# Experts' inner rows turned by VectorE and four SBUF-to-SBUF transfers in place of TensorE transposes

## The diff under test

For slots 2 to 38 the hidden rows no longer pass TensorE. ScalarE and VectorE write the ReLU to `hs` as before; VectorE turns it in blocks of 32x32 into `turned`; SyncE issues four transfers of 128 KB, one for each group of 32 partitions, that lay it out in `spread` over 128 partitions, with runs of 1 KB; `dh` and `dl` are then read from `spread`. The inner dimension comes out in another order inside each 128, so the rows of w2 are laid out in that order on the host. Slots 0, 1 and the last keep the transposes on TensorE, and write the ReLU with a stride so that the order is the same. The diff:

```diff
--- before.py
+++ after.py
@@ -172,6 +172,34 @@
 
         hs = cen
         yb = x2
+
+
+        turned = sb("turned", [P, FF], f32)
+        spread = sb("spread", [P, FF], f32)
+
+        def grouped(k0):
+
+            return spread[:, :].rearrange("p (g k t) -> p g k t", g=4, k=KF)[:, :, k0:k0 + 4, :]
+
+        def by_group(x):
+
+            return x.rearrange("p k (g t) -> p g k t", g=4)
+
+        def strips(x):
+
+            return x.rearrange("p (k j f) -> p k j f", k=4, j=4)
+
+        def interleaved(x):
+
+            return x.rearrange("p (k f j) -> p k j f", k=4, j=4)
+
+        def on_array(s, last=False):
+
+            return last or isinstance(s, int) and s < TABLED
+
+        def moved(s):
+
+            return s - TABLED + 1
         xg = [prob[:, :, :].rearrange("p h t -> p (h t)"), xg1[:, :]]
         xg_second = stage[:, 1, 0, :]
 
@@ -239,6 +267,7 @@
         tx_tp, tx_hi, tx_lo, m1, h0_ev, h1_ev = sems("tx_tp tx_hi tx_lo m1 h0_ev h1_ev")
         g0_tp, g1_tp, g0_hi, g1_hi, g0_lo, g1_lo = sems("g0_tp g1_tp g0_hi g1_hi g0_lo g1_lo")
         y_ev, y_half = sems("y_ev y_half")
+        turned_d, spread_in = sems("turned_d spread_in")
         out_st = [sem(f"out_st{i}") for i in range(4)]
 
         block = ctx.enter_context(nc.Block())
@@ -430,8 +459,17 @@
                 to = stage[:, bass.ds(p % RING, 1), :, :].rearrange("p o l n -> p (o l n)")
                 sp.dma_start(to, experts[bass.ds(row, P), :]).then_inc(done, 16)
 
+            def spread_hidden(s):
+
+                wait_alone(sp, turned_d, moved(s), passed)
+                wait_alone(sp, g1_lo, s, passed)
+                for g in range(4):
+                    sp.dma_start(spread[:, g * (FF // 4):(g + 1) * (FF // 4)], turned[g * 32:(g + 1) * 32, :]).then_inc(spread_in, 16)
+
             def slot(c, u, has):
                 s = c * 4 + u
+                if has(0) and not final(has):
+                    spread_hidden(s)
                 if has(0):
                     lo = bound(sp, i_load, s - TABLED, RING)
                     hi = bound(sp, i_load, s - TABLED + 1, RING)
@@ -771,7 +809,7 @@
                     i.then_inc(mm2_done, 1)
                 if final(has):
                     hidden_half(s, 1)
-                elif has(0):
+                elif has(0) and on_array(s):
                     hidden(s)
             slot_steps(pe, slot, 1)
 
@@ -915,20 +953,34 @@
                 act.wait_ge(tx_tp, s + 1)
                 copy(xh[:, :, :], quad(S_ps), tx_hi)
 
-            def relu(s):
+            def relu(s, last=False):
 
                 act.wait_ge(m1, s + 1)
-                act.activation(hs[:, 0:HALF], H_ps[:, 0:HALF], ACT.Relu).then_inc(h0_ev, 1)
-
-            def hidden_low(s):
-
-                act.wait_ge(g0_tp, s + 1)
-                copy(dh[:, 0:4, :], quad(X_ps), g0_hi)
-
-            def hidden_up(s):
-
-                act.wait_ge(g1_tp, s + 1)
-                copy(dh[:, 4:8, :], quad(T1), g1_hi)
+                if on_array(s, last):
+                    if last:
+                        act.wait_ge(turned_d, moved(s) - 1)
+                    act.activation(interleaved(hs[:, 0:HALF]), strips(H_ps[:, 0:HALF]), ACT.Relu).then_inc(h0_ev, 1)
+                else:
+                    at_least(act, turned_d, moved(s) - 1)
+                    act.activation(hs[:, 0:HALF], H_ps[:, 0:HALF], ACT.Relu).then_inc(h0_ev, 1)
+
+            def hidden_low(s, last=False):
+
+                if on_array(s, last):
+                    act.wait_ge(g0_tp, TABLED + 1 if last else s + 1)
+                    copy(dh[:, 0:4, :], quad(X_ps), g0_hi)
+                else:
+                    act.wait_ge(spread_in, moved(s) * 64)
+                    copy(by_group(dh[:, 0:4, :]), grouped(0), g0_hi)
+
+            def hidden_up(s, last=False):
+
+                if on_array(s, last):
+                    act.wait_ge(g1_tp, TABLED + 1 if last else s + 1)
+                    copy(dh[:, 4:8, :], quad(T1), g1_hi)
+                else:
+                    act.wait_ge(spread_in, moved(s) * 64)
+                    copy(by_group(dh[:, 4:8, :]), grouped(4), g1_hi)
 
             def hidden(s):
 
@@ -986,10 +1038,10 @@
                 s = c * 4 + u
                 if has(0):
                     hidden(s - 1)
-                    relu(s)
+                    relu(s, final(has))
                 else:
                     act.wait_ge(mm2_done, NT + s - 1)
-                    hidden_up(s - 1)
+                    hidden_up(s - 1, True)
                 if has(1):
                     rows(s + 1)
                 mid, end = piece_bounds(act, s, has)
@@ -997,7 +1049,7 @@
                     split_pieces(act, *mid, raw_in, 16, high)
                 if final(has):
                     act.wait_ge(y_half, 1)
-                    hidden_low(s)
+                    hidden_low(s, True)
                 if has(-1):
                     scaled(c, u, has)
                 if has(0) or has(1):
@@ -1226,21 +1278,44 @@
                 dve.wait_ge(tx_hi, s + 1)
                 less(xl[:, :, :], quad(S_ps), xh[:, :, :], tx_lo)
 
-            def relu(s):
+            def relu(s, last=False):
 
                 dve.wait_ge(m1, s + 1)
-                at_least(dve, g1_tp, s)
-                dve.tensor_scalar(hs[:, HALF:], H_ps[:, HALF:], 0.0, None, ALU.max).then_inc(h1_ev, 1)
-
-            def hidden_low(s):
+                if on_array(s, last):
+                    if not last:
+                        at_least(dve, g1_tp, s)
+                    else:
+                        dve.wait_ge(turned_d, moved(s) - 1)
+                    dve.tensor_scalar(interleaved(hs[:, HALF:]), strips(H_ps[:, HALF:]), 0.0, None, ALU.max).then_inc(h1_ev, 1)
+                else:
+                    dve.wait_ge(g1_tp, TABLED)
+                    at_least(dve, turned_d, moved(s) - 1)
+                    dve.tensor_scalar(hs[:, HALF:], H_ps[:, HALF:], 0.0, None, ALU.max).then_inc(h1_ev, 1)
+
+            def turn(s):
+
+                dve.wait_ge(h0_ev, s + 1)
+                dve.wait_ge(h1_ev, s + 1)
+                at_least(dve, spread_in, (moved(s) - 1) * 64)
+                dve.transpose(turned[:, :].rearrange("p (j k t) -> p k j t", j=4, k=KF), hs[:, :].rearrange("p (k j f) -> p k j f", k=KF, j=4)).then_inc(turned_d, 1)
+
+            def hidden_low(s, last=False):
 
                 dve.wait_ge(g0_hi, s + 1)
-                less(dl[:, 0:4, :], quad(X_ps), dh[:, 0:4, :], g0_lo)
-
-            def hidden_up(s):
+                if on_array(s, last):
+                    less(dl[:, 0:4, :], quad(X_ps), dh[:, 0:4, :], g0_lo)
+                else:
+                    dve.wait_ge(spread_in, moved(s) * 64)
+                    less(by_group(dl[:, 0:4, :]), grouped(0), by_group(dh[:, 0:4, :]), g0_lo)
+
+            def hidden_up(s, last=False):
 
                 dve.wait_ge(g1_hi, s + 1)
-                less(dl[:, 4:8, :], quad(T1), dh[:, 4:8, :], g1_lo)
+                if on_array(s, last):
+                    less(dl[:, 4:8, :], quad(T1), dh[:, 4:8, :], g1_lo)
+                else:
+                    dve.wait_ge(spread_in, moved(s) * 64)
+                    less(by_group(dl[:, 4:8, :]), grouped(4), by_group(dh[:, 4:8, :]), g1_lo)
 
             def hidden(s):
 
@@ -1355,10 +1430,12 @@
                 s = c * 4 + u
                 if has(0):
                     hidden(s - 1)
-                    relu(s)
+                    relu(s, final(has))
+                    if not final(has):
+                        turn(s)
                 else:
                     dve.wait_ge(mm2_done, NT + s - 1)
-                    hidden_up(s - 1)
+                    hidden_up(s - 1, True)
                 if has(1):
                     rows(s + 1)
 
@@ -1367,7 +1444,7 @@
                     split_pieces(dve, *mid, split_hi, 1, low)
                 if final(has):
                     dve.wait_ge(y_half, 1)
-                    hidden_low(s)
+                    hidden_low(s, True)
                 if has(0) or has(1):
                     split_pieces(dve, *end, split_hi, 1, low)
             slot_steps(dve, slot, TABLED)
...
-    second = inputs["moe2_w2"].reshape(NE, KD, 2, P, DM).transpose(0, 1, 3, 2, 4).reshape(NE, KD, P, FF)
+    second = inputs["moe2_w2"].reshape(NE, KD, 2, 4, P // 4, DM).transpose(0, 1, 4, 3, 2, 5).reshape(NE, KD, P, FF)
```

## The program it belongs to

```python
def _attn_ref(q, k, v):             # 8 x 8 heads, 576 rows in chunks of 64, head size 64
    scores = scale * np.matmul(q_c, k_c.transpose(0, 1, 2, 4, 3))
    scores = scores - np.max(scores, axis=-1, keepdims=True)
    attn = np.exp(scores)
    attn = attn / (np.sum(attn, axis=-1, keepdims=True) + 1e-09)
    out = np.matmul(attn, v_c)

def _moe_ref(x, w_in, w_out, g_ln): # 4608 x 512 -> 1024 -> 512
    h = x @ w_in
    ...
    ln = (solu - mu) / np.sqrt(var + 1e-06) * g_ln
    return (ln @ w_out).astype(np.float32)

def _moe2_ref(x, w_gate, w_output_gate, w1, w2):  # 8 experts, top 1
    logits = x @ w_gate
    e_idx = np.argmax(logits, axis=1)
    ...
    for e in range(E):
        mask = e_idx == e
        if not mask.any():
            continue
        h = np.maximum(x[mask] @ w1[e], 0.0)
        ye = h @ w2[e]
        out[mask] = gate_w[mask, None] * eom[mask, e, None] * ye
    return out.astype(np.float32)
```

## Where the time went without the edit

| | |
|---|---|
| median of 3 runs (lowest to highest) | 1028.43 us (1028.3 to 1028.86) |
| span of the profiled execution | 1027.2 us |
| TensorE busy, whole span | 1010.6 us (98%) |
| VectorE, ScalarE, GpSimd busy | 54%, 39%, 24% of the span |
| chain that ended last: TensorE, DMA | 94%, 2% |
| TensorE busy, 580 to 980 us | all but nothing of each 40 us |
| VectorE busy, 580 to 980 us | 12.77 to 18.66 us of each 40 |
| TensorE granted clock, 540 to 980 us | 1.00 |
| DMA engines' share, 580 to 620 and 900 to 940 us | 0.46 and 0.31 |

### Its profile

How to read it: one execution, slowest core, us unless ns; L and a number is a source line. 1 busy time by engine, 2 the same in 40 slices (tenths; PEclk the granted TensorE clock), 3 DMA queues, 4 the chain that set the end, 5 groups by cost and what they waited for, 6 DMA issues and landing times.

```text
span 1027.2 us, 24297 instructions
## 1 busy us (share of the span) xinstructions
PE 1010.6 (98%) x7343; PEld 839.0 (82%) x7344; DVE 551.4 (54%) x1143; ACT 396.3 (39%) x732; POOL 250.7 (24%) x457
## 2 busy tenths in 40 slices
PE   7999999999999999999999999999999999999997
PEld 5888888888888888888878888888888888888885
DVE  6886767677676767676547444233333432442521
ACT  6544443444443444434333334243343322432421
POOL 5681312112121212021323222212222222222211
PEclk9999999999999999999999999999999999999999
DMA  9352222222111222210014445233232431331110
GB/s 323 133 186 84 84 81 76 83 83 83 54 60 63 83 83 83 73 63 31 23 52 155 154 141 164 82 114 123 74 121 94 128 116 41 106 119 60 40 35 31
DMA packets 41602, 97.17 MB, mean 95 GB/s; under 512 B 8254, under 2 KB 8382, under 8 KB 41536
## 3 DMA queue, kind: packets, MB, share of 16 engines
q1 hardware_dynamic: 32000, 75.28, 22.1%
q0 software_dynamic: 9248, 20.70, 6.3%
q10 hardware_dynamic: 288, 0.27, 0.1%
HBM read 76.66 MB, written 20.60 MB: 95 GB/s over the span
## 4 chain that ended last, share of the span: by engine, by line
PE 94%; DMA 2%; issue 1%; DVE 1%; ACT 1%; SPq 0%; POOL 0%; POOLq 0%; ACTq 0%; DVEq 0%
PE H_ps L479 39%; PE Y_ps L479 39%; PE X L471 8%; PE S L471 3%; PE X L626 2%; PE S L610 2%; PE L_ps L597 1%; DMA stage<-in_moe_w_in 1%; PE L_ps L479 1%; DMA stage<-in_experts 0%; DMA xg<-x_rows,slot_rec 0%; POOL route_table L1463 0%; DMA route_table<-rec,posi 0%; DVE wx L1017 0%; ACT wx L803 0%
## 5 line engine op out<-in xcount | busy, mean ns | idle before, releaser
L479 PE MATMUL Y_ps<-wx,dh 128*128 128x512 f32 (+1 forms) x1184 | 375.9, 398 | 0.4 <-DVE dl L1017 0.4
L479 PE MATMUL H_ps<-wx,xh 128*128 (+1 forms) x960 | 262.8, 395 | 0.4 <-DVE xl L1017 0.2
L479 PEld LDWEIGHTS Y_ps<-wx,dh 128*128 128x128 f32 x1184 | 214.2, 188 | 41.1 <-DVE dl L1017 1.1
L479 PE MATMUL Y_ps<-wx,dl 128*128 128x512 f32 (+1 forms) x592 | 231.6, 391 | 0.0
L479 PEld LDWEIGHTS H_ps<-wx,xh 128*128 128x128 f32 x960 | 175.6, 188 | 34.6 <-issue 0.8
L479 PE MATMUL H_ps<-wx,xl 128*128 (+1 forms) x480 | 148.0, 390 | 0.0
L1017 DVE TENSOR_TENSOR dl<-X,dh 128x512 fp32r<-128x512 f32 x152 | 97.7, 684 | 90.4 <-ACT dh L785 89.9
L1017 DVE TENSOR_TENSOR wx<-stage,wx (+1 forms) x58 | 70.4, 1225 | 119.3 <-ACT wx L983 119.3
L479 PEld LDWEIGHTS Y_ps<-wx,dl 128*128 128x128 f32 x592 | 111.1, 188 | 24.6
L479 PEld LDWEIGHTS H_ps<-wx,xl 128*128 128x128 f32 x480 | 90.1, 188 | 19.1
L785 ACT ACTIVATE dh<-X 128x512 fp32r<-128x512 f32 x152 | 81.9, 592 | 10.5 <-PE X L471 6.1
(11 more groups left out here) (215 smaller groups left out, 1141.7 us busy)
## 6 DMA issues: line engine op xcount, KB each, us to landing
stage<-in_experts SPq DMA_DIRECT2D x64, 512.0 KB, 3.5
stage<-in_q SPq DMA_DIRECT2D x36, 256.0 KB, 3.8
stage<-in_v SPq DMA_DIRECT2D x36, 256.0 KB, 3.4
x_rows<-x SPq DMA_DIRECT2D x36, 256.0 KB, 2.5
stage<-in_k SPq DMA_DIRECT2D x35, 256.0 KB, 4.6
stage<-in_moe_w_out SPq DMA_DIRECT2D x4, 512.0 KB, 6.7
stage<-in_moe_w_in SPq DMA_DIRECT2D x3, 512.0 KB, 7.0
slot_rec<-route_table POOLq DMA_DIRECT2D x40, 2.0 KB, 2.5
```

What stands on the lines that cost most here:

```text
L479: i = pe.matmul(acc[:, c0:c0 + HALF], x[:, kk, :], w(part, kk * cols + c0), start=first and x is hi and part == 0, stop=last and x is lo)
```

## Measured

Run time went up by 0.95%.

The changed kernel took 1037.78 us (median of 4 runs, 1036.82 to 1040.8) against 1028.43 us before (four runs too, 1028.3 to 1028.86): a ratio of 1.0095, 95% interval 1.008 to 1.011. It is slower by 9.35 us, where 991 us was predicted.

The account below looks back on a forecast made before the run. TensorE was taken as the bound from 540 us on. Removing its transposes in 37 slots, 37 x 1.03 = 38 us, gave 1028.4 - 38 = 990 us; with 1 us allowed for late transfers, 991 us, between 988 and 1004.

Parts of the forecast that it names:

- TensorE is the bound, the eight transposes are on its path: From 540 us on TensorE waits only 0.4 us; eight hidden transposes per slot stand between Y_ps(s-1) and H_ps(s+1).
- 37 x 1.03 = 38 us: Slots 2 to 38 on TensorE: removing eight transposes of 1.03 us a slot saves 38 us, if transfers are in time.
- The block transpose costs 1.2 us and is off the path: VectorE's 128x1024 block transpose after the ReLU: estimated 1.2 us, from 0.69 us for 512 columns.
- The transfers land 6 to 7 us after the first product, over a microsecond before they are needed: Four 128 KB transfers take 3.5 to 4.5 us, landing 6 to 7 us after H_ps(s); ScalarE needs them near 8.
- In slots that split more pieces of weights the margin is used up, and SyncE comes to the transfers later, behind its loads: Slots splitting more weight pieces: the 0.7 us left before Y_ps(s) is used up; 1 us allowed in total.
- The way to the other side, transfers queueing behind the loads, 5 us late in most slots, 1045 us: SyncE waits out each 512 KB load; Y_ps waits some 2.5 us, 37 x 1.5 us net, about 1045 us; slower 0.06.

## Afterwards

### Why the prediction was wrong

The main cause of the 9.35 us is SyncE's program order. The transfers that replace TensorE's transposes were put into the instruction stream that loads the experts' weights, behind loads that wait for the landing of the one before. Ahead of the transfers of slot 2 stand the first eight loads; they kept SyncE until 572.8 us, 15.6 us after the rows of slot 2 had been turned. Behind them come four loads for slot 2 and four for slot 3: 4 x 4.6 us and about 2.8 us of transfers make 21 us from one set of transfers to the next, in slots that otherwise take 11.4. TensorE waited 12.6, 7.7 and 6.7 us for the turned rows of slots 2, 3 and 4, and these slots took 23.8, 22.3 and 20.9 us. With the loads as they were, and the same four transfers issued by ScalarE behind its first pieces of weights, the kernel took 1007.3 us. Issuing the same loads two at a time brought the kernel from 1037.8 to 1017.5 us and did nothing (1028.9 us) to the kernel without the change; with the pairs, and slots 2 to 5 left on TensorE besides, it took 1001.2 us.

Point by point:

- **TensorE is the bound, the eight transposes are on its path.** Right. Most slots from 10 on follow it, at 11.36 us a slot instead of 12.24.
- **37 x 1.03 = 38 us.** Mis-sized. The 1.03 us is the busy time of eight pipelined transposes from the first start to the last end, and the next product began 0.79 us after that first start (805.36 to 806.15). In sequence the slot became 0.88 us shorter, so the gross gain was 37 x 0.88 = 32.6 us, 5.5 us less. What counts is the distance between the starts of what stands before and behind.
- **The block transpose costs 1.2 us and is off the path.** Right: 1.25 us.
- **The transfers land 6 to 7 us after the first product, over a microsecond before they are needed.** Mis-sized, without a cost in quiet slots. They landed some 8.3 us after it, and ScalarE, which was to find them there, waited 1.59 us for them; in the slot shown they left behind a load, at 802.84 us, 1.2 us after the rows had been turned. `dl` was still done about 1 us before the second product began, so TensorE saw nothing of it.
- **"In slots that split more pieces of weights the margin is used up, and SyncE comes to the transfers later, behind its loads. I allow 1 us in total for that in the likeliest case."** This is the step that failed. The mechanism was named and its size was not worked out. It cost 27 us in three waits of TensorE. The numbers were there before: 3.5 us to land a load of 512 KB, and the wait for the landing in the loop that issues the next. In a slot of four loads this is an estimate of 10.5 us (three landings waited out, 3 x 3.5) before the issuing itself, against the 1 us or so by which the transfers could be late. Before the change the same backlog was invisible, because a ring of eight buffers lay between the loads and their use and TensorE waited 0.4 us.
- **The way to the other side, transfers queueing behind the loads, 5 us late in most slots, 1045 us.** It was the right mechanism in the wrong place: the transfers of three slots of 37 left 11 to 16 us after their rows were turned, not most slots by a little. Moving only the first set of transfers forward shows that it is SyncE's time as a sum: slot 2 won 11 us, slot 3 lost 7, slot 4 stayed near 21 us (20.7 against 20.9), and the kernel took 1039.4 us.

The account of the profiled executions, slot by slot: slots 2 to 4 took 31.3 us longer than before, slots 5 to 38 took 22.9 us less (34 x 0.88 = 29.9 us won, 7.0 us lost in single slots), slot 1 took 1.15 us longer, and what stands ahead of it and behind slot 38 0.2 us. That makes 9.8 us, by which the spans differ. Within it, TensorE's second products were busy for 8.0 us more in all (381.6 + 233.9 us against 375.9 + 231.6), most of it in slots 2 to 4: between 575 and 635 us the granted clock was 0.79 in the mean. How much of this reached the kernel's time is not shown, since SyncE set the pace there.

Two other explanations fell. It is not the load on the DMA engines: with the same bytes sent from ScalarE's queue behind its first pieces of weights the kernel took 1007.3 us, in the changed kernel the engines were busier (0.60) in a stretch without waits than in the bad one (0.45 to 0.48), and between 560 and 640 us they were no busier than in the kernel before (0.49 against 0.50), where TensorE did not wait. It is not the clock by itself: with TensorE kept busy through the waits the mean clock between 575 and 635 us rose from 0.79 to 0.89, the transfers left at the same times within 0.7 us, and the kernel took 1039.4 us.

What stays open: the small losses of single late slots, 7.0 us in all (13.3 us in slot 8, 12.4 in slot 18, 12.9 in slot 31), which were there with single loads and went with the paired ones. In the changed kernel the chain ahead of the second product of slot 31 runs through GpSimd's transfers, a scatter of finished rows of 5.3 us, the read of a slot's record of 3.9 and the gather of its rows of 3.6, one after another; with slots 2 to 4 left on TensorE and single loads the same three took 5.4, 4.1 and 5.7 us, and that slot 18.1 us. Why these were slower beside single loads was not tested.

### What to carry to other kernels

When an operation moves from a compute engine to transfers, look first at the program of the engine that issues them: add up, for the worst stage and not for the mean one, everything that stands before them, and count the landings that it waits for above all. A stream that ran far ahead of its users could afford such waits; a transfer that is needed within the same slot can't stand in it. The place within the program is worth as much as the queue: the same four transfers from ScalarE's queue gave 1052.6 us ahead of its first pieces of weights and 1007.3 us behind them.

### What the runs showed of the hardware

- The ReLU of the slots that stay on TensorE writes every fourth element of a row (steps of 16 bytes) in the changed kernel. That took ScalarE 1.09 us instead of 0.60 for 128x512, and VectorE 1.05 us instead of 0.69. The Trainium skill ("SBUF — State Buffer", Door 1: The DMA port swizzle) says that the memory has lines of 16 bytes and that an access which crosses to a new line pays; the rows agree. The same note calls a stride of up to 4 float32 free; the step of exactly 4 measured here was not. It stayed off the path, because in slots 0 and 1 the transposes that read it come a whole product later; in the last slot `dh` started 3.2 us after the ReLU in both kernels.
- A block transpose of 128x1024 float32 on VectorE took 1.25 us, and SyncE or ScalarE spent 0.6 us on the issue of each transfer of 128 KB, so that four cost mostly 2.5 to 3.1 us of its program.
- After waits of 7 to 13 us the granted clock of TensorE fell: 0.79 in the mean between 575 and 635 us. The 24 matmuls of the second product took 7.0 us behind the first long wait and 8.63 and 8.27 us behind the next two, against 5.71 us in slot 8 at a granted clock of 1.00. With TensorE kept busy through the waits the mean was 0.89, and the 24 matmuls of slot 4 took 7.11 us.
